# Loading and splitting the first projection weights block by block during the attention phase

## What was changed

The weights of group 0 (blocks 0 to 2) are no longer loaded as two transfers of 768 KB (gate and value), but as three pairs of 256 KB, one pair for each block, with a semaphore for each block. Their places in SyncE's order change: block 0 behind unit 3, block 1 behind unit 5, block 2 behind unit 6. The two transfers of group 1 move behind unit 7. On ScalarE block 1 is rounded after unit 4 instead of 3, block 2 after 5 instead of 3, block 3 after 6 instead of 5, block 4 after 7 instead of 6; block 5 stays after unit 7. `REST_AFTER` on GpSimd is as it was: `{4: (0,), 5: (1,), 6: (2,), 7: (3,), 8: (4,), 9: (5,), ...}`.

```diff
+        early_in = [sem(f"early_in{f}") for f in range(3)]
...
+            def load_early(f):
+                for i in range(2):
+                    w = (w_gate, w_val)[i][:, P * f:P * f + P]
+                    sp.dma_start(w_raw[:, 0, 2 + i, :, P * f:P * f + P], w.rearrange("(k p) f -> p k f", p=P)
+                                 ).then_inc(early_in[f], 16)
+
             load_unit(0)
             load_unit(1)
             load_unit(2)
-            load_weight(0, 0)
             load_unit(3)
-            load_weight(0, 1)
+            load_early(0)
             load_unit(4)
             load_unit(5)
+            load_early(1)
+            load_unit(6)
+            load_early(2)
+            load_unit(7)
             load_weight(1, 0)
-            load_unit(6)
             load_weight(1, 1)
-            load_unit(7)
...
             def weight_round(f):
                 g, w = f // 3, slice(P * (f % 3), P * (f % 3) + P)
-                act.wait_ge(weight_in[g], 32)
+                act.wait_ge(early_in[f] if f < 3 else weight_in[g], 32)
...
-            ROUND_AFTER = {2: (0,), 3: (1, 2), 5: (3,), 6: (4,), 7: (5,), 8: (6,), 9: (7,), 10: (8,),
+            ROUND_AFTER = {2: (0,), 4: (1,), 5: (2,), 6: (3,), 7: (4, 5), 8: (6,), 9: (7,), 10: (8,),
                            13: (9,), 14: (10,), 15: (11,)}
```

## The program it belongs to

```python
# retention-like attention: B, H, S, head_dim = 4, 8, 576, 64
scores = scale * q @ k.T;  ret = scores * Dmat[h]          # Dmat: gamma**(i-j) below the diagonal
attn = ret @ v                                            # -> x, 2304 tokens x 512
# gated MLP, d_ff 1536
x = (sigmoid(x @ w_gate) * (x @ w_val)) @ w_out
# mixture of 8 experts, 2 picked for each token, hidden 1024
top2, top2_w = router(x @ r_gate, x @ r_noise, noise)
out[mask] += top2_w[mask, k] * (maximum(x[mask] @ w1[e], 0) @ w2[e])
```

## The kernel as it stood

| what | value |
|---|---|
| time, median of 3 | 1006.22 us |
| profiled execution: its time, its span | 1008.01 us, 1006.2 us |
| TensorE busy | 985.7 us (98%) |
| GpSimd, ScalarE busy | 179.5 us (18%), 332.9 us (33%) |
| 0 to 25 us: TensorE busy, granted clock, GB/s | 16.55 us, 1.00, 329 |
| 25 to 50 us: the same | 22.31 us, 0.93, 340 |
| 50 to 75 us: the same | 25.00 us, 1.00, 246 |
| 75 to 100 us: the same | 25.00 us, 1.00, 197 |

### One profiled run, no edit

How to read it: one execution, slowest core, us unless ns; L and a number is a source line. 1 busy time by engine, 2 the same in 40 slices (tenths; PEclk the granted TensorE clock), 3 DMA queues, 4 the chain that set the end, 5 groups by cost and what they waited for, 6 DMA issues and landing times.

```text
span 1006.2 us, 15342 instructions
## 1 busy us (share of the span) xinstructions
PE 985.7 (98%) x6108; PEld 906.4 (90%) x6108; DVE 389.4 (39%) x956; ACT 332.9 (33%) x572; POOL 179.5 (18%) x162
## 2 busy tenths in 40 slices
PE   6899999999999999999999999999999999999996
PEld 5789989999998998998998999989898989898994
DVE  5355341411420420330234556727273644536320
ACT  1332332521512511521433434425242433334320
POOL 3675440010020020020020311020202011111102
PEclk9999999999999999999999999999999999999998
DMA  9976389520020020020018177174644646351403
GB/s 329 340 240 204 130 264 302 167 89 1 0 94 0 0 94 0 0 70 24 1 64 272 65 148 233 39 213 112 178 94 117 155 113 158 105 135 21 115 12 41
DMA packets 74953, 119.24 MB, mean 119 GB/s; under 512 B 14160, under 2 KB 43216, under 8 KB 73744
## 3 DMA queue, kind: packets, MB, share of 16 engines
q1 hardware_dynamic: 58576, 78.10, 25.2%
q0 software_dynamic: 12432, 35.29, 14.5%
q10 hardware_dynamic: 3888, 5.06, 1.4%
HBM read 89.78 MB, written 41.33 MB: 130 GB/s over the span
## 4 chain that ended last, share of the span: by engine, by line
PE 96%; DMA 3%; issue 0%; SPq 0%; POOLq 0%; ACT 0%; POOL 0%; DVE 0%; ACTq 0%
PE bank L520 29%; PE bank L522 29%; PE bank L521 29%; DMA kv_in<-vn 2%; PE bank L532 2%; PE bank L598 1%; PE bank L568 1%; PE bank L577 1%; PE bank L553 1%; DMA result<-y_out,idx 1%; PE bank L590 1%; PE bank L570 1%; POOLq L85 0%; PE bank L608 0%; SPq L386 0%
## 5 line engine op out<-in xcount | busy, mean ns | idle before, releaser
L520 PE MATMUL bank<-x_hi,w_sb 128*128 128x384 f32 x576 | 195.4, 339 | 0.2 <-DVE x_lo L1044 0.2
L522 PE MATMUL bank<-x_hi,w_sb 128*128 128x384 f32 x576 | 192.7, 335 | 0.0
L521 PE MATMUL bank<-x_lo,w_sb 128*128 128x384 f32 x576 | 192.6, 334 | 0.0
L1044 DVE TENSOR_TENSOR h_raw<-bank,sig 128x384 f32<-128x384 f32 x64 | 35.7, 557 | 241.5 <-PE bank L522 241.5
L1485 POOL DMA_INDIRECT result<-y_out,idx x40 | 62.6, 1565 | 358.8 <-ACT y_out L945 246.0
L520 PEld LDWEIGHTS bank<-x_hi,w_sb 128*128 128x128 f32 x576 | 108.2, 188 | 1.2 <-issue 0.3
L1470 POOL DMA_INDIRECT rows_scratch<-yt,slot_i x36 | 38.6, 1072 | 396.0 <-DVE slot_i L1152 386.9
L521 PEld LDWEIGHTS bank<-x_lo,w_sb 128*128 128x128 f32 x576 | 108.2, 188 | 0.2
L522 PEld LDWEIGHTS bank<-x_hi,w_sb 128*128 128x128 f32 x576 | 108.1, 188 | 0.0
L520 PE MATMUL bank<-wo_hi,h_hi 128*128 128x512 f32 x216 | 86.5, 400 | 0.0
L520 PE MATMUL bank<-xa_hi,w_hi 128*128 128x384 f32 x256 | 85.8, 335 | 0.0
(11 more groups left out here) (156 smaller groups left out, 1782.9 us busy)
## 6 DMA issues: line engine op xcount, KB each, us to landing
w_in<-w SPq DMA_DIRECT2D x8, 2048.0 KB, 9.5
w_raw<-w SPq DMA_DIRECT2D x32, 512.0 KB, 7.3
rows_scratch<-pads POOLq DMA_DIRECT2D x8, 1290.0 KB, 25.2
xa_in<-rows_scratch SPq DMA_DIRECT2D x32, 192.0 KB, 6.7
result<-zeros POOLq DMA_DIRECT2D x1, 4864.0 KB, 50.8
qk_in<-qT SPq DMA_DIRECT2D x16, 288.0 KB, 3.2
qk_in<-kT SPq DMA_DIRECT2D x16, 288.0 KB, 4.4
kv_in<-kn SPq DMA_DIRECT2D x16, 256.0 KB, 4.9
```

Source lines behind the costliest of these rows:

```text
L520: pe.matmul(o, a_hi, b_hi, start=first, stop=False)
L521: pe.matmul(o, a_hi, b_lo, start=False, stop=False)
L522: return pe.matmul(o, a_lo, b_hi, start=False, stop=last)
L1044: return dve.tensor_tensor(o, a, b, op)
```

## Expected

TensorE was taken to bound the kernel nearly everywhere (98% busy), the loads between 25 and 30 us. Stalls of 7.5 us less 4.3 us gain, plus 0.6 us for the clock, gave 1010.0 us, range 1007.5 to 1014.0.

## Measured

Change in run time: +0.72%.

| | before | after |
|---|---|---|
| time, median | 1006.57 us (1006.06 to 1007.70) | 1014.36 us (1012.49 to 1015.38) |
| profiled execution: its time, its span | 1008.01 us, 1006.2 us | 1013.62 us, 1011.8 us |
| TensorE busy | 985.7 us | 986.2 us |

The ratio is 1.0072, with a 95% interval of 1.0059 to 1.0085: the change makes the kernel slower. The work on TensorE is the same (6,108 matmuls in both). What grew between these two profiled executions is its idle time: the clock fell once in each.

A forecast was written before the change was run, and what follows sets the result against it.

The forecast's parts named there:

- The waits: Next unit's key decay behind rests of blocks 1 to 4 on GpSimd: TensorE stalls, 7.5 us in all.
- The gain at unit 4: Unit 4's scores and states, 25 to 50 us: 2.7 us from earlier loads, 1.6 us from clock, about 4.3 us.
- The clock behind the new waits: Stalls of 1.9 us may lower TensorE's clock: 2 to 5 us more, weighed in with 0.6 us.
- The net: Whole kernel: 7.5 us loss less 4.3 us gain, 3.2 us slower; with 0.6 us for the clock, 3.8 us.
- The other side: GpSimd's stalls cost half, other waits absorbing them, and early loads give all 4.3 us: 1005.7 us; faster 0.06.

The follow-up runs named there:

- two other kernels: The kernel before with ScalarE's and GpSimd's later orders, old loads: 1006.75 us; the kernel before with only ScalarE's rounding order: 1017.89 us.
- A single wait of 1.9 us: The changed kernel with GpSimd's rests of blocks 1, 2 and 4 one unit later, only block 3's at its old place: 1006.05 us.
- a single one of 2.5 us: The changed kernel with GpSimd's rests of blocks 1 to 3 one unit later, only block 4's at its old place: 1008.28 us.
- the one without waits: The changed kernel with GpSimd's rests of blocks 1 to 4 one unit later too: 1004.08 us, and 1004.30 us on another chip.

## Afterwards

### Why the prediction was right in its direction and mechanism, and low in its size

The main cause: the change moves the rounding of projection blocks 1 to 4 one attention unit later on ScalarE but leaves GpSimd's order. There each block's rest (what the rounding leaves over, so it has to wait for the rounding) stands ahead of the next unit's key decay, which that unit's chunk states need. So the chunk states of units 6 to 9 wait on TensorE for 1.87, 1.52, 1.89 and 2.53 us, 7.8 us in all. With the rounding order alone put on the kernel before, the waits were the same and the time was 1017.89 us (1006.73 before). With that order taken back from the changed kernel it was 1004.37 us, and with GpSimd's order moved along it was 1004.08 us.

The changed kernel's sum by parts is 1006.6 - 2.6 (loads) + 7.8 (idle) = 1011.8 us, and 2.5 us for the clock make the median of 1014.36. In the second set of runs of the changed kernel the clock cost 3.7 us (1015.57 us, against 1004.1 + 7.8 = 1011.9).

- **The waits.** The prediction built them from one turn of the kernel before: the keys are ready 5.45 us after the previous unit's output, and TensorE wants them 3.59 us after it. It gave 1.95 us for blocks 1, 3 and 4 and 1.65 for block 2, 7.5 us in all. Measured: 7.8. The last was 0.6 us longer than predicted, as ScalarE's rounding began 0.33 us later there, and unit 9's key decay took 1.36 us instead of 1.04, as it already had before the change.
- **The gain at unit 4.** The prediction took 2.7 us from the loads, as 1,024 KB at 380 GB/s, and 1.6 us from the clock. The last load of unit 4 landed 2.7 us sooner (its key decay at 25.60 us instead of 28.27), and the timeline of the profiled execution did gain 4.2 us by the first projection block (31.16 instead of 35.38 us). The median gained 2.6. In the profiled execution before (1008.01 us) the clock fell at this place. With the same loads and waits as long, it didn't fall there in the traces of two other kernels, and only 5 of 21 executions of the kernel before, run beside the experiments, took 1007.56 us or more. So the 1.6 us were in the profile, but most likely not in the median. This is the first mis-sized term.
- **The clock behind the new waits.** The prediction thought of 2 to 5 us if the new waits lower the clock, and counted only 0.6 us of it. At the medians of the two sets of four executions it was 2.5 and 3.7 us, and this is the second mis-sized term. A single wait of 1.9 us cost just its length (1006.05 us, where 1004.1 + 1.9 = 1006.0), a single one of 2.5 us another 1.7 us in 9 of 11 executions, and the four in a row took the clock down once in one profile and twice in another of the changed kernel and three times in that of the rounding order alone, there already behind the first wait, of 1.88 us.
- **The net.** 4.3 was given to the gain where 2.6 was right, and 0.6 to the clock where 2.5 or more was right. These make up 3.6 of the 4.0 us between the forecast net of 3.8 us and the measured 7.8. The 1014.36 us lie 0.4 us above the stated range of 1007.5 to 1014.0.
- **The other side.** The way to a faster kernel that was named (the waits absorbed to one half by others) did not come about. Idle time went to the end in full: with half of each rest behind the key decay, 2.54 us of waits were left and the kernel took 2.6 us more than the one without waits on the same chip.
- **A hidden loss in the loads.** Cut into transfers of one block, with rows of 512 bytes, group 0's weights move at 288 to 324 GB/s instead of 366 to 387. At the old places this cutting alone made the kernel 1.4 us slower (1008.26 us). The prediction left this out. One of the three blocks still stood ahead of unit 4, so by proportion some 0.4 of the 1.3 us that the cutting cost should have come off its 2.7 us. The landing was 2.7 us sooner all the same, and no run shows what made up for it.

### What to carry to other kernels

When a producer is moved later on one engine, look at everything that stands behind its consumer in the other engines' program order, not only at whether the data still come in time for their own use. The block's rest was in time for TensorE in every kernel here; what came late was an unrelated product one place behind it, and moving that consumer too made a loss of 7.8 us a gain of 2.6. Compare a profile's own time with the median of the plain runs before taking a clock loss from it as a gain to be had. When new idle stretches of about two microseconds are added to a busy TensorE, count their length in full and a loss of clock beside it: here four of them cost 2.5 to 3.7 us more, one of 2.5 us cost 1.5 to 1.7 us more, and one of 1.9 us nothing more in 11 executions, though a wait of 1.88 us did lower the clock in another kernel.

### What the runs showed of the hardware that was not expected

**The clock falls in some executions and not in others, at the same waits.** Of the changed kernel's eight executions the mean granted clock was 0.997 in the fastest (1012.49 us) and 0.992 in the slowest (1017.01 us), with the same program and data. The Trainium skill, page "TensorE: Matmul & The Clock Gate", section "What's actually happening", says that the chip's watch on the engine's activity runs freely and does not start with the kernel. The spread here fits that, though no run here shows the watch itself: waits of 0.3 to 1.0 us never took the clock down enough to be seen (11 executions within 1.0 us), a single one of 1.9 us did not in 11, and one of 2.5 us did in 9 of 11. Of two traces with all four long waits, from two kernels, one lost its clock already behind the first wait, of 1.88 us (attention products 1.97 us), and one not before the last (1.07 us behind the first). Attention products took 1.97 us at the lower of the two levels (1.2 GHz) and 1.07 us at the higher (2.4 GHz).

**Cutting a load into rows of 512 bytes is not free.** Three transfers of 256 KB with rows of 512 bytes in place of one of 768 KB with rows of 1,536, at the same place and with the same bytes, took the rate down by some 20% while they ran, and unit 4's last load landed 1.3 us later. Whether the shorter rows or the larger number of transfers did it was not tested.
